# Attention and two dense layers on one core: deeper load rings, a new order of bias loads, reciprocals and scores, and one subtraction moved to GpSimd

### What is the reference?

```python
scores = scale * np.matmul(q, k.transpose(0, 1, 3, 2))
cum = np.cumsum(np.maximum(s, 0.0), axis=-1)
bias = -(cum[:, :, :, None] - cum[:, :, None, :])
scores = np.where(causal, -1000000000.0, scores + np.minimum(bias, 0.0))
scores = scores - np.max(scores, axis=-1, keepdims=True)
attn = np.exp(scores)
attn = attn / (np.sum(attn, axis=-1, keepdims=True) + 1e-09)
attn_out = np.matmul(attn, v)
x = attn_out.transpose(0, 2, 1, 3).reshape(B * S, H * D)
h = np.maximum(np.maximum(x @ w1, x @ w2), x @ w3)   # 512 -> 768
x = h @ w_out                                        # 768 -> 512
y = (x @ w_a) * (x @ w_b) @ w_out2                   # 512 -> 1536 -> 512
```

### What does the change do?

The loaded q and k get three buffers instead of two and the loaded v two instead of one, with one load of v more at the start. In SyncE's queue the bias rows of jobs up to 7 go ahead of the loads of q, k and v of their slot. From job 10 on k's low part is subtracted by GpSimd, between the split of v and the normalisation. VectorE makes the reciprocal of a two-tile job ahead of the low parts of the slot, and that of a three-tile job in the middle of the mixed slot. In the mixed slots (9 to 24) TensorE runs the first scores of the next job ahead of the output of the one before.

```diff
+QK_RING = 3
+
+K_FIRST = FIRST[0] + 1
+
+
 def first_scores(n):
...
             start = nc.sbuf_base
-            qk_raw = [sb(f"qk_raw{b}", [P, 2 * SEQ], F32) for b in range(2)]
+            qk_raw = [sb(f"qk_raw{r}", [P, 2 * SEQ], F32) for r in range(QK_RING)]
             qk_st = [sb(f"qk_st{b}", [P, 4, SEQ], F32R) for b in range(2)]
-            v_raw = sb("v_raw", [P, QT, DH], F32)
+            v_raw = [sb(f"v_raw{b}", [P, QT, DH], F32) for b in range(2)]
             v_st = [sb(f"v_st{b}", [P, QT, 2 * DH], F32R) for b in range(2)]
...
         tail_zero = sem("tail_zero")
-        qk_loaded = [sem("qk_loaded0"), sem("qk_loaded1")]
+        qk_loaded = [sem(f"qk_loaded{r}") for r in range(QK_RING)]
         bias_loaded = [sem("bias_loaded0"), sem("bias_loaded1")]
-        v_loaded = sem("v_loaded")
-        upper_done, lower_done, qk_split = sem("upper_done"), sem("lower_done"), sem("qk_split")
+        v_loaded = [sem("v_loaded0"), sem("v_loaded1")]
+        upper_done, lower_done, q_split = sem("upper_done"), sem("lower_done"), sem("q_split")
+        k_split, k_split_pool = sem("k_split"), sem("k_split_pool")
         v_hi_done, v_split = sem("v_hi_done"), sem("v_split")
...
+        def need_split(eng, n):
+
+            need(eng, q_split, n + 1)
+            if n < K_FIRST:
+                need(eng, k_split, n + 1)
+            else:
+                eng.wait_ge(k_split_pool, n - K_FIRST + 1)
+
         block = ctx.enter_context(nc.Block())
...
             def load_qk(x):
-                need(sp, upper_done, x - 1)
-                need(sp, qk_split, 2 * (x - 1))
-                dst, src = qk_raw[x % 2][:, :], qk[head(x), :, :]
+                need(sp, upper_done, x - QK_RING + 1)
+                need_split(sp, x - QK_RING)
+                dst, src = qk_raw[x % QK_RING][:, :], qk[head(x), :, :]
                 if keys(x) < SEQ:
                     dst = dst.rearrange("p (a n) -> p a n", a=2)[:, :, 0:keys(x)]
                     src = src.rearrange("p (a n) -> p a n", a=2)[:, :, 0:keys(x)]
-                sp.dma_start(dst, src).then_inc(qk_loaded[x % 2], 16)
+                sp.dma_start(dst, src).then_inc(qk_loaded[x % QK_RING], 16)
             def load_v(x):
-                need(sp, v_split, x)
+                need(sp, v_split, x - 1)
                 js = tiles(x)[-1] + 1
-                sp.dma_start(v_raw[:, 0:js, :], v[head(x), :, 0:js * DH].rearrange("p (j d) -> p j d", d=DH)
-                             ).then_inc(v_loaded, 16)
+                sp.dma_start(v_raw[x % 2][:, 0:js, :], v[head(x), :, 0:js * DH].rearrange("p (j d) -> p j d", d=DH)
+                             ).then_inc(v_loaded[x % 2], 16)
...
             load_qk(2)
+            load_v(1)
             load_w1(0)
...
             for n in range(N_SLOTS):
+                if n + 2 < HEADS:
+                    load_bias(n + 2, cum_row[n + 2:n + 3, :, :].bitcast(F32))
                 if n != FIRST[0] - 1 and live(n + prepared(n) + 1):
                     load_qk(n + prepared(n) + 1)
-                if live(n + 1):
-                    load_v(n + 1)
-                if n + 2 < HEADS:
-                    load_bias(n + 2, cum_row[n + 2:n + 3, :, :].bitcast(F32))
-                elif live(n + 2):
+                if live(n + 2):
+                    load_v(n + 2)
+                if n + 2 >= HEADS and live(n + 2):
                     if n + 2 == HEADS:
...
-                pool.wait_ge(qk_loaded[x % 2], 16 * (x // 2 + 1))
+                pool.wait_ge(qk_loaded[x % QK_RING], 16 * (x // QK_RING + 1))
                 need(pool, score_done, TB[max(x - 1, 0)])
                 cols = keys(x)
                 nc.gpsimd.tensor_scalar(qk_st[x % 2][0:DH, 0:2, 0:cols],
-                                        qk_raw[x % 2][0:DH, :].rearrange("p (a n) -> p a n", a=2)[:, :, 0:cols],
+                                        qk_raw[x % QK_RING][0:DH, :].rearrange("p (a n) -> p a n", a=2)[:, :, 0:cols],
                                         1.0, 1.0, ALU.mult, ALU.mult).then_inc(upper_done, 1)
+
+            def split_k(x):
+                pool.wait_ge(lower_done, x + 1)
+
+                pool.wait_ge(v_split, x)
+                hi = keys(x)
+                nc.gpsimd.tensor_tensor(qk_st[x % 2][DH:P, 3, 0:hi], qk_raw[x % QK_RING][DH:P, 0:hi],
+                                        qk_st[x % 2][DH:P, 1, 0:hi].bitcast(F32), ALU.subtract).then_inc(k_split_pool, 1)
             def normalise(n, k):
                 if k == 0:
                     pool.wait_ge(rden_done, n + 1)
+                    if live(n + 1):
+                        need(pool, k_split_pool, n + 2 - K_FIRST)
                 i = tiles(n)[k]
                 part = soft[n % 2][:, OFF[i]:OFF[i] + KEYS[i]]
...
             def split_v(n):
-                pool.wait_ge(v_loaded, 16 * (n + 1))
+                pool.wait_ge(v_loaded[n % 2], 16 * (n // 2 + 1))
                 need(pool, pv_done, n - 1)
                 js = tiles(n)[-1] + 1
-                nc.gpsimd.tensor_scalar(v_st[n % 2][:, 0:js, 0:DH], v_raw[:, 0:js, :], 1.0, 1.0, ALU.mult, ALU.mult
+                nc.gpsimd.tensor_scalar(v_st[n % 2][:, 0:js, 0:DH], v_raw[n % 2][:, 0:js, :], 1.0, 1.0, ALU.mult, ALU.mult
                                         ).then_inc(v_hi_done, 1)
                 pool.wait_ge(v_hi_done, n + 1)
-                nc.gpsimd.tensor_tensor(v_st[n % 2][:, 0:js, DH:2 * DH], v_raw[:, 0:js, :],
+                nc.gpsimd.tensor_tensor(v_st[n % 2][:, 0:js, DH:2 * DH], v_raw[n % 2][:, 0:js, :],
                                         v_st[n % 2][:, 0:js, 0:DH].bitcast(F32), ALU.subtract).then_inc(v_split, 1)
...
                     split_v(n)
+                if live(n + 1) and n + 1 >= K_FIRST:
+                    split_k(n + 1)
                 for k in range(tile_count(n)):
...
-                act.wait_ge(qk_loaded[x % 2], 16 * (x // 2 + 1))
+                act.wait_ge(qk_loaded[x % QK_RING], 16 * (x // QK_RING + 1))
                 need(act, score_done, TB[max(x - 1, 0)])
                 cols = keys(x)
                 nc.scalar.activation(qk_st[x % 2][DH:P, 1:3, 0:cols],
-                                     qk_raw[x % 2][DH:P, :].rearrange("p (a n) -> p a n", a=2)[:, :, 0:cols],
+                                     qk_raw[x % QK_RING][DH:P, :].rearrange("p (a n) -> p a n", a=2)[:, :, 0:cols],
                                      ACT.Copy).then_inc(lower_done, 1)
...
                 lo, hi = queries(x)
-                nc.vector.tensor_tensor(qk_st[x % 2][DH:P, 0, lo:hi], qk_raw[x % 2][DH:P, SEQ + lo:SEQ + hi],
-                                        qk_st[x % 2][DH:P, 2, lo:hi].bitcast(F32), ALU.subtract).then_inc(qk_split, 1)
+                nc.vector.tensor_tensor(qk_st[x % 2][DH:P, 0, lo:hi], qk_raw[x % QK_RING][DH:P, SEQ + lo:SEQ + hi],
+                                        qk_st[x % 2][DH:P, 2, lo:hi].bitcast(F32), ALU.subtract).then_inc(q_split, 1)
             def split_k(x):
+                if x >= K_FIRST:
+                    return
                 dve.wait_ge(lower_done, x + 1)
                 hi = keys(x)
-                nc.vector.tensor_tensor(qk_st[x % 2][DH:P, 3, 0:hi], qk_raw[x % 2][DH:P, 0:hi],
-                                        qk_st[x % 2][DH:P, 1, 0:hi].bitcast(F32), ALU.subtract).then_inc(qk_split, 1)
+                nc.vector.tensor_tensor(qk_st[x % 2][DH:P, 3, 0:hi], qk_raw[x % QK_RING][DH:P, 0:hi],
+                                        qk_st[x % 2][DH:P, 1, 0:hi].bitcast(F32), ALU.subtract).then_inc(k_split, 1)
...
                 neg_scores(n, 2)
+                if tile_count(n) == 2:
+                    reciprocal(n)
                 for k in range(tile_count(m)):
                     pt_lo_sub(m, k)
-                reciprocal(n)
+                if tile_count(n) > 2:
+                    reciprocal(n)
                 if n < FIRST[0] - 1:
...
                     max_1(c, rows[0])
+                if tile_count(n) < QT:
+                    reciprocal(n)
                 split_k(n + 1)
                 if tile_count(m) == QT:
...
                 for k in range(3 if tile_count(m) == QT else 1, tile_count(m)):
                     pt_lo_sub(m, k)
-                reciprocal(n)
+                if tile_count(n) == QT:
+                    reciprocal(n)
                 if rows:
...
                     pe.wait_ge(upper_done, n + 1)
-                    pe.wait_ge(qk_split, 2 * (n + 1))
+                    need_split(pe, n)
                     pe.wait_ge(bias_loaded[n % 2], 32 * (n // 2 + 1))
...
                 share(n, 2)
-                output(m)
                 for k in first_scores(n + 1):
                     scores(n + 1, k)
+                output(m)
```

### What did one profiled run look like?

The page is one execution under the profiler, slowest core; times in us unless marked ns, Lnnn a source line. Parts: engine busy times, 40 slices in busy tenths (PEclk is TensorE's granted clock), DMA queues, the critical chain, the costliest instruction groups (busy, mean ns, idle before and its releaser), DMA issues.

```text
span 953.3 us, 16860 instructions
## 1 busy us (share of the span) xinstructions
PE 912.0 (96%) x5992; PEld 895.2 (94%) x5992; DVE 641.0 (67%) x1369; ACT 482.3 (51%) x1071; POOL 339.1 (36%) x453
## 2 busy tenths in 40 slices
PE   3779899999999999999999999999999999999998
PEld 2578899999999999999999999999999999999998
DVE  6889878877766667664226587868577675676750
ACT  4777776676565655644223445443344443444420
POOL 6867555544243342331001423342133422234200
PEclk9999999999999999999999999999999999999999
DMA  3645232222222122200030342222131112111101
GB/s 117 217 154 159 76 110 66 66 67 93 66 63 59 41 88 66 63 9 15 15 122 2 117 138 95 88 68 73 39 134 60 51 50 76 53 58 54 45 1 67
DMA packets 32225, 71.42 MB, mean 75 GB/s; under 512 B 3600, under 2 KB 18032, under 8 KB 32112
## 3 DMA queue, kind: packets, MB, share of 16 engines
q1 hardware_dynamic: 32144, 70.36, 23.3%
HBM read 60.40 MB, written 9.88 MB: 74 GB/s over the span
## 4 chain that ended last, share of the span: by engine, by line
PE 93%; issue 2%; DVE 2%; ACT 1%; POOL 1%; DMA 1%; SPq 0%; POOLq 0%; DVEq 0%; ACTq 0%
PE bank L1417 28%; PE bank L1292 24%; PE bank L1424 16%; PE bank L1312 8%; PE bank L1243 6%; PE bank L1273 6%; PE bank L1259 5%; DVE soft L942 0%; POOL soft L548 0%; DMA qk_st<-cum_row 0%; DMA qk_raw<-in_qk 0%; ACT soft L619 0%; ACT qk_st L610 0%; DMA x_raw<-in_s 0%; POOL qk_st L539 0%
## 5 line engine op out<-in xcount | busy, mean ns | idle before, releaser
L548 POOL TENSOR_SCALAR soft<-soft,rden 128x576 f32<-128x576 f32 (+4 forms) x160 | 102.3, 658 | 215.5 <-DVE rden L928 215.5
L1292 PE MATMUL bank<-xs_hi,w_hi 128*128 128x256 f32 (+1 forms) x576 | 173.7, 302 | 2.5 <-DVE xs_lo L963 1.9
L1292 PE MATMUL bank<-xs_hi,w_lo 128*128 128x256 f32 (+1 forms) x576 | 170.4, 296 | 0.0
L1292 PE MATMUL bank<-xs_lo,w_hi 128*128 128x256 f32 (+1 forms) x576 | 170.3, 296 | 0.0
L942 DVE CUSTOM_DVE_ANT_0 soft<-bank,causal 64x576 f32<-64x576 f32 (+4 forms) x160 | 85.3, 540 | 46.1 <-PE bank L1243 44.7
L619 ACT ACTIVATE soft<-soft,neg_max 64x576 f32<-64x576 f32 (+4 forms) x160 | 96.0, 600 | 36.0 <-DVE neg_max L942 34.8
L1292 PEld LDWEIGHTS bank<-xs_hi,w_hi 128*128 128x128 f32 x576 | 109.1, 189 | 4.0 <-DVE xs_lo L963 2.1
L1292 PEld LDWEIGHTS bank<-xs_lo,w_hi 128*128 128x128 f32 x576 | 109.3, 190 | 1.1
L1292 PEld LDWEIGHTS bank<-xs_hi,w_lo 128*128 128x128 f32 x576 | 109.1, 189 | 0.0
L1243 PE MATMUL bank<-qk_st 128*128 128x256 f32 (+4 forms) x384 | 92.8, 358 | 16.9 <-DMA qk_st<-cum_row 14.0
L951 DVE TENSOR_TENSOR pt_lo<-bank,pt_hi 128x320 fp32r<-128x320 f32 (+4 forms) x160 | 76.0, 488 | 47.3 <-ACT pt_hi L626 45.3
(11 more groups left out here) (127 smaller groups left out, 2188.8 us busy)
## 6 DMA issues: line engine op xcount, KB each, us to landing
qk_raw<-in_qk SPq DMA_DIRECT2D x32, 576.0 KB, 3.9
raw_even<-in_w SPq DMA_DIRECT2D x18, 512.0 KB, 3.6
raw_odd<-in_w SPq DMA_DIRECT2D x17, 512.0 KB, 3.4
w_raw<-in_w SPq DMA_DIRECT2D x16, 384.0 KB, 3.9
v_raw<-in_v SPq DMA_DIRECT2D x32, 160.0 KB, 2.2
y_raw<-y_dram SPq DMA_DIRECT2D x3, 1536.0 KB, 8.3
outT<-o_stage SPq DMA_DIRECT2D x24, 192.0 KB, 1.9
qk_raw<-in_qk SPq DMA_DIRECT2D x8, 256.0 KB, 3.2
```

The lines of the kernel that those rows point to most:

```text
L548: nc.gpsimd.tensor_scalar(part, part, rden[n % 2][:, i:i + 1], 1.0, ALU.mult, ALU.mult).then_inc(prob_done, 1)
L1292: ins = nc.tensor.matmul(up_ps[g][:, 0:width1(c)], up1_w(w, f, g, kc), x[:, kc, 0:width1(c)], start=(kc == 0 and at == 0), stop=(kc == KC ...
```

### What were the times without the change?

| what | before |
|---|---|
| median of three runs | 954.92 us |
| the profiled execution's own time | 955.04 us |
| its span in the profile | 953.3 us |
| granted TensorE clock | 1.00 |
| TensorE busy, matmuls | 912.0 us (96%) |
| VectorE busy | 641.0 us (67%) |
| ScalarE busy | 482.3 us (51%) |
| GpSimd busy | 339.1 us (36%) |
| chain that ended last | TensorE 93%, issue 2%, VectorE 2%, ScalarE, GpSimd and DMA 1% each |

### What was expected?

TensorE, busy 96% of the span, was taken to bound the kernel, so only its idle time could be won: 954.9 - 9 (mixed slots) - 3 (attention alone) = 943 us, 938 to 949 in 8 of 10 cases.

### What happened to the run time?

About level: a run takes 0.31% less time than it did.

| what | before | after |
|---|---|---|
| median, each beside the other on one chip | 955.05 us | 952.3 us (951.93 to 952.53, 8 runs) |
| ratio after to before, 95% interval | | 0.9969 (0.9959 to 0.998) |
| span in the profile | 953.3 us | 950.9 us |
| TensorE busy | 912.0 us | 912.6 us |
| VectorE busy | 641.0 us | 637.1 us |

What follows compares the result with a forecast made beforehand.

Steps and rivals of the forecast that it cites:

- Either part alone covers TensorE's gap of 0.58 us ahead of the output, 9 us in all: Mixed slots: scores in the gap or 0.76 us off VectorE each cover TensorE's 0.58 us idle; 9 us gained.
- The 12.3 us from which the 9 us were taken: TensorE's 20 waits at line 1273 for the last low part of the transposed probabilities; some, up to 1.6 us, partly stay.
- priced at the 0.76 us that VectorE is spared: Mixed slots: VectorE spent 0.76 us on k's low part; GpSimd taking it over removes that from VectorE.
- The room on GpSimd: Mixed slots: GpSimd idles 5.56 us ahead of its normalisation, so it can take over k's low part.
- The slower time of which the prediction warned, 23 us more from a late k: From job 10 on, late k delays scores of 30 jobs by 0.76 us each: 966 us; slower given 0.06.
- The bias rows' 4.8 us are worth 3 us: Attention-alone slots, 20 to 60 us: bias rows go first, removing 4.8 us of TensorE waits; 3 us gain counted.
- VectorE, ScalarE and GpSimd, busy for 15 to 16 of 20 us, would keep part of the gain: Attention-alone slots: engines busy 15.35, 15.81 and 15.98 of 20 us, so slots can't shrink by all TensorE waits.
- the earlier reciprocal might shorten these slots: Attention-alone slots: more than the forecast gain comes if the earlier reciprocal shortens them too; no size given.

### Why was the prediction wrong: 2.75 us for 12 us?

The forecast was 943 us (938 to 949), 12 us faster. The kernel takes 952.3 us beside 955.05 us: the direction was right, the size too large by a factor of four. The main cause of the 2.75 us is the exchange in the mixed slots: TensorE runs the next scores ahead of the output. With that exchange alone undone the kernel took 957.1 us, a ratio of 1.0023 (1.0013 to 1.0033) to the kernel before, that is slower; with it, the ratio is 0.9969 (0.9959 to 0.998). So everything else in the change (deeper load buffers, bias rows first, earlier reciprocals, k's low part on GpSimd) brought no gain by itself. Of these, the move of k and the order of the bias rows were undone one at a time; the buffers and the reciprocals were not.

**"Either part alone covers TensorE's gap of 0.58 us ahead of the output, 9 us in all": the failed step for the mixed slots.** The two parts were the scores run in the gap and k's subtraction taken off VectorE. The stretch from the first transposes of job 8 to those of job 25, and the mean slot from job 17 to job 22, show them one by one:

| k's low part on | next scores | stretch, us | a steady slot, us |
|---|---|---|---|
| VectorE | behind the output (kernel before) | 183.01 | 11.33 |
| GpSimd | behind the output | 183.16 | 11.66 |
| VectorE | ahead of the output | 179.65 | 11.07 |
| GpSimd | ahead of the output (changed kernel) | 179.11 | 11.25 |

The first row lacks the deeper buffers, the earlier reciprocals and the new order of bias rows that the other three have. Within those three the exchange gains 4.05 us and the move 0.54 us, with a loss of 0.18 us in each steady slot; two kernels whose mixed slots are those of the changed one took 178.92 and 179.13 us, so the 0.54 us is only just clear of what runs differ by. Idle time of TensorE from 60 to 240 us fell from 11.5 to 6.7 us, by 4.8 us instead of 9 us, and the gap of a steady slot was still 0.38 us with both parts in place. The 12.3 us from which the 9 us were taken also held 2.2 us of waits in the slots of attention alone; 10.1 us lay in the mixed slots.

- The move was priced at the 0.76 us that VectorE is spared. Not priced was what GpSimd's instruction does to VectorE's next one. In the steady slot GpSimd worked from 167.71 to 169.14 us, and VectorE's subtraction for q, released by the same copy of ScalarE, was recorded for 1.84 us instead of 0.76 us and ended 0.62 us after GpSimd. 0.76 us saved, 1.08 us paid. With k on VectorE again and the exchange kept, q's took 0.76 us and the steady slot 11.07 us instead of 11.25 us. The Trainium skill, page SBUF — State Buffer, section "Who interferes with whom", says that the port pair which VectorE and GpSimd share is an exclusive lock, and that a VectorE instruction with two SBUF inputs contends with a GpSimd instruction that reads SBUF; the trace agrees, 1.84 us for 0.76 us. VectorE's operations with an input in PSUM kept their time: taking 128x512 scores out of PSUM lasted 0.67 to 0.69 us beside GpSimd as alone.
- The room on GpSimd (5.56 us idle before its normalisation, 3.93 us after the change) was real and did not matter. GpSimd's k came in time; no wait of TensorE is put down to it. The slower time of which the prediction warned, 23 us more from a late k, did not occur.
- The gap was taken for slack to be filled. It is the end of a closed loop: the output, ScalarE's copy of it, VectorE's sum and its further work up to the last low part, the next output. The slot is as long as the loop, and the gap is what TensorE's own work lacks to it. In the changed kernel VectorE works without a break from the sum at 175.43 us to its last low part, which ends at 183.87 us; the output follows at 183.97 us. ScalarE's last high part had been done since 181.78 us.
- Two runs show how little single links do. With q's subtraction moved out of GpSimd's way it took 0.75 us, and VectorE waited 0.72 us for ScalarE instead; the gap was 0.42 us and the kernel slower by 2.5 us than the changed one. With h's low part put into VectorE's wait of 1.15 us ahead of the sum, its waits for ScalarE's high parts rose from 9.9 to 18.9 us and the gap stayed at 0.38 us; the time did not change (0.9967 for 0.9969). What VectorE is spared at one place it waits for ScalarE at the next, so ScalarE's chain is hardly shorter than VectorE's.
- The exchange did help because it took the scores out of the way between the output and the dense work whose result ScalarE copies. Rows of a steady slot, whose output started at 174.11 us before:

```profile
178.40 0.44 ACT L648 ACTIVATE m_tmp<-bank 128x320 f32<-128x320 f32 x1 [0.64 <-PE bank L1292]
...
179.04 0.29 DVE L951 TENSOR_TENSOR pt_lo<-bank,pt_hi 128x128 fp32r<-128x128 f32 x1 [0.36 <-ACT pt_hi L626]
```

  and at 172.77 us in the changed kernel:

```profile
176.60 0.44 ACT L675 ACTIVATE m_tmp<-bank 128x320 f32<-128x320 f32 x1 [0.19 <-PE bank L1327]
...
177.36 0.29 DVE L980 TENSOR_TENSOR pt_lo<-bank,pt_hi 128x128 fp32r<-128x128 f32 x1
...
183.97 0.35 PE L1308 MATMUL bank<-pt_hi,v_st 128*128 128x256 f32 x1 [0.38 <-issue]
```

  The copy of the dense work began 4.29 us after the output before, 3.83 us after it now, and VectorE's first low part 4.93 and 4.59 us after it. Which link holds the loop now is read from these timelines; the run with k on VectorE agrees (its stretch from sum to last low part was 8.25 us instead of 8.44 us, its slot 0.18 us shorter), but no run closed the gap, so this part is argued, not shown.

**"The bias rows' 4.8 us are worth 3 us": the failed step for the slots of attention alone.** The waits did go, from 4.8 to 2.2 us; 1.4 us of either number lie ahead of 15 us, before this stretch, and stayed. The stretch from the first transposes of job 0 to those of job 8 took 38.06 us before and 39.79 us after. A reason stands in the trace of the kernel before. There TensorE waited 0.73 us for bias rows, ran the scores of one job from 37.76 to 38.95 us, and VectorE took the first of them at 40.80 us, straight from its splits:

```profile
40.11 0.77 DVE L920 TENSOR_TENSOR w_lo<-w_raw,w_hi 128x512 fp32r<-128x512 f32 x1
40.80 0.28 DVE L942 CUSTOM_DVE_ANT_0 soft<-bank,causal 128x128 f32<-128x128 f32 x1
```

In the changed kernel the same scores ran at 36.75 us and VectorE took them at 41.84 us. Results that lay 1.9 us unused gain nothing by coming 1 us earlier; TensorE waited instead for v's split (2.9 us, new) and for VectorE's work on the scores (4.9 us, before 1.3 us). With the bias rows put back behind q, k and v, 1.9 us of bias waits returned and the stretch took 39.77 us, the same; the kernel took 952.81 us (0.9975, 0.9966 to 0.9984). A way that does set these slots, or nearly, runs over ScalarE and VectorE: with ScalarE's 0.38 us copy moved behind two exponentials, VectorE's sum waited 1.11 us and the stretch grew to 44.38 us.

The prediction did warn that VectorE, ScalarE and GpSimd, busy for 15 to 16 of 20 us, would keep part of the gain; it took a part off where the whole was due. It also held that the earlier reciprocal might shorten these slots. It did not: VectorE's wait for exponentials ahead of it rose from 0.3 to 3.3 us, while its wait of 4.4 us for high parts went. Whether these slots really became slower by 1.7 us isn't settled. One run with the same code there took 38.44 us, so a run differs from another by more than a microsecond. What is seen is that some splits of the dense weights on VectorE take 1.1 to 1.2 us instead of 0.7 to 0.8 us, beside GpSimd's work; undoing the earlier reciprocal or the deeper buffers was not tried.

**The rest.** From job 25 to job 39 TensorE has next to no idle time, and the stretch became 0.26 us shorter; from there to the last matmul the time became 0.32 us longer. The forecast counted nothing there. Sum of the stretches: +1.73 - 3.90 - 0.26 + 0.32 = -2.11 us, with a span shorter by 2.4 us; 0.2 us of that lie behind the last matmul.

### What carries over to other kernels?

Before a wait is priced, follow what it produces. If the result then lies unused longer than the wait lasted, as the scores did here that ended at 38.95 us and were taken at 40.80 us behind a wait of 0.73 us, expect nothing from that wait, however large its row. In a pipeline whose engines hand work round in fixed order, the gap of the busiest engine is the difference between its work and the loop of all; find the loop and count what a change takes out of it, link by link, and look which chain is next when one is shortened. Before work goes from VectorE to GpSimd, look at what VectorE will run beside it: here a 64x576 subtraction with both operands in SBUF took 0.76 us alone and 1.84 us beside GpSimd's.

### What did the runs show of the hardware?

- Two-operand subtractions on VectorE from SBUF are blocked by GpSimd's, not slowed in proportion. The run with h's low part moved has the clearest pair (timeline):

```profile
166.33 1.42 POOL L563 TENSOR_TENSOR qk_st<-qk_raw,qk_st 64x576 fp32r<-64x576 f32 x1 [0.26 <-ACT qk_st L637]
166.37 2.00 DVE L935 TENSOR_TENSOR qk_st<-qk_raw,qk_st 64x576 fp32r<-64x576 f32 x1
```

  GpSimd began 0.04 us earlier and ended at 167.75 us; VectorE ended at 168.37 us, 0.62 us later. That is 0.62 us in both kernels, though VectorE began 0.04 us after GpSimd here and 0.21 us after it in the changed kernel. VectorE counts as busy all the while, so the busy sums of the page hide the blocking: its busy time fell by 3.9 us only. The subtractions for k on it fell from 29.7 to 5.8 us, and the same 40 subtractions for q rose from 26.9 to 45.2 us.
- The same 64x576 subtraction takes 1.43 us on GpSimd and 0.76 us on VectorE, a ratio of 1.9. The Trainium skill, page GPSIMD Engine Reference, section "4.1 Engine selection", states about twice for two-input operations, with which this agrees.
- A load of bias rows held SyncE's queue for 0.59 us when its source was the SBUF tile `cum_row`, and for 0.27 to 0.29 us in most cases when it was the copy in device memory, `cum_dram`; two such loads, 1.2 us a slot, went ahead of the loads of q and k. With them behind again the kernel's time was the same within its interval.
